# Input split of the first MLP's chunk 0 moved to GpSimd, and TensorE's order of hidden blocks around the end of attention

### Which function is being tuned?

```python
# attention, B=4, H=8, S=576, D=64
decay = cum[:, :, :, None] - cum[:, :, None, :]          # cum = cumsum(log f)
scores = np.where(causal, -1e9, q @ k.T / sqrt(D) + decay)
attn = np.exp(scores - scores.max(-1)); attn = attn / (attn.sum(-1) + 1e-9)
x = (attn @ v) as [B * S, H * D]                          # 2304 x 512
# first MLP, w_in 512 x 2048, w_out 2048 x 512
h = x @ w_in
x = np.maximum(0.01 * h, h) @ w_out
# second MLP, w2_in 512 x 1024, w2_out 1024 x 512
h = x @ w2_in
solu = h * softmax(h)
out = ((solu - mean) / sqrt(var + 1e-6) * g_ln) @ w2_out
```

### Which lines change?

GpSimd makes both parts of chunk 0's input, right after it has split the first half of the last pair's `v`; ScalarE and VectorE no longer do so. TensorE does `hidden` of block 0 ahead of the last transposes of the last pair, and block 1 between the two halves of the last weighing. The last reciprocals are turned after that weighing, into banks 4 and 5. In chunk 0 `hidden` is issued three blocks ahead of `project`.

```diff
@@ -284,6 +284,8 @@
         FIRST_COLS = ((0, 2 * P), (2 * P, S))
+        last_rows = bank[:, 4:6, :].rearrange("p a b -> p (a b)")[:, 0:S]
+
         def turned_view(k, i):
             n = P if i < QB - 1 else LAST
@@ -495,10 +497,22 @@
                 nc.gpsimd.tensor_tensor(v_hl[hh][:, :, D:2 * D], v_raw[hh][:], f32(v_hl[hh][:, :, 0:D]), ALU.subtract
                                         ).then_inc(v_lo, 1)
+            def first_chunk():
+
+                pool.wait_ge(x_done, PPB)
+                for k in range(KD):
+                    nc.gpsimd.tensor_scalar(xh[0][:, k, :], xT[:, k, 0:CH], 1.0, 1.0, ALU.mult, ALU.mult).then_inc(xs_hi, 1)
+                for k in range(KD):
+                    pool.wait_ge(xs_hi, k + 1)
+                    nc.gpsimd.tensor_tensor(xl[0][:, k, :], xT[:, k, 0:CH], f32(xh[0][:, k, :]), ALU.subtract
+                                            ).then_inc(xs_lo, 1)
+
             def pair(hp):
                 known = isinstance(hp, int)
                 for hh in range(2):
                     split_v(hp, hh, known and hp == 0)
+                    if known and hp == PAIRS - 1 and hh == 0:
+                        first_chunk()
                     if not (known and hp == PAIRS - 1):
                         split_qk(hp + 1, hh, False)
@@ -628,8 +642,6 @@
                         exp(hp, k + AHEAD)
                     elif not last:
                         exp(hp + 1, k + AHEAD - STEPS)
-                    if last and k >= STEPS - KD:
-                        chunk_hi(0, 0, k - STEPS + KD)
             act.wait_ge(consts, 5)
             act.wait_ge(dve_consts, 5)
@@ -638,7 +650,6 @@
             pair(0, True, False)
             with act.Fori(1, PAIRS - 1) as hp:
                 pair(hp, False, False)
-            act.wait_ge(x_done, PPB)
             pair(PAIRS - 1, False, True)
             spread_rinv(PAIRS - 1)
             copy_low(PAIRS - 1, 0, 1)
@@ -833,11 +844,11 @@
                     dve.wait_ge(rinv_spread, hp)
                 nc.vector.reciprocal(rinv[:, :, 0:QB], sums_e[:, :, 0:QB]).then_inc(rinv_done, 1)
-            def normalise(hp, pair_offset):
+            def normalise(hp, pair_offset, row):
                 dve.wait_ge(rinv_row, hp + 1)
                 dve.wait_ge(o_done, 4 * hp + 4)
-                nc.vector.tensor_tensor(xflat[:, bass.ds(pair_offset, S)], rinv_rows, o_pair[:], ALU.mult
+                nc.vector.tensor_tensor(xflat[:, bass.ds(pair_offset, S)], row, o_pair[:], ALU.mult
                                         ).then_inc(x_done, 1)
             def offset(hp):
@@ -865,12 +876,10 @@
                     if k == 7 and not first:
                         if not last:
                             dve.wait_ge(sc_ready, STEPS * hp + STEPS + 2)
-                        normalise(hp - 1, offset(hp - 1))
+                        normalise(hp - 1, offset(hp - 1), rinv_rows)
                     if k == 8:
                         combine(hp, 0, 0)
                     lower(hp, k)
-                    if last and k >= STEPS - KD:
-                        chunk_lo(0, 0, k - STEPS + KD)
             dve.wait_ge(consts, 5)
             for k in range(AHEAD):
@@ -882,7 +891,7 @@
             combine(PAIRS - 1, 0, 1)
             combine(PAIRS - 1, 1, 0)
             combine(PAIRS - 1, 1, 1)
-            normalise(PAIRS - 1, offset(PAIRS - 1))
+            normalise(PAIRS - 1, offset(PAIRS - 1), last_rows)
             def split_wout(n):
@@ -1039,14 +1048,14 @@
                                                sc[i][0:rows, P * j:P * j + P], ident[0:rows, 0:rows])
                 last.then_inc(turned, 1)
-            def turn_rinv(hp):
+            def turn_rinv(hp, row):
                 pe.wait_ge(rinv_spread, hp + 1)
                 for i in range(QB):
                     rows = P if i < QB - 1 else LAST
                     if rows < P:
                         pe.sem_inc(waited)
-                    turned_rinv = nc.tensor.transpose(rinv_rows[:, P * i:P * i + rows],
+                    turned_rinv = nc.tensor.transpose(row[:, P * i:P * i + rows],
                                                       rinv_wide[0:rows, i, :, :].rearrange("p h d -> p (h d)"),
                                                       ident[0:rows, 0:rows])
                 turned_rinv.then_inc(rinv_row, 1)
@@ -1075,17 +1084,37 @@
                 if j == last_key:
                     last.then_inc(pv_done, 1)
+            def hidden(cn, p, n, first):
+                s = NF * cn + n
+                if first:
+                    pe.wait_ge(win_lo, n + 1)
+                if n == 0:
+                    pe.wait_ge(xs_lo, KD * cn + KD)
+                if not (first and n < 4):
+                    pe.wait_ge(h_act, s - 3)
+                elif n == 0:
+                    pe.wait_ge(sc_read, STEPS * PAIRS)
+                elif n == 2:
+                    pe.wait_ge(x_done, PAIRS - 1)
+                o = bank[:, hidden_bank(n), 0:CH]
+                passes = [(w, x, k) for k in range(KD) for w, x in ((winh, xh[p]), (winl, xh[p]), (winh, xl[p]))]
+                for m, (w, x, k) in enumerate(passes):
+                    last = mm(o, w[:, n, k, :], x[:, k, :], start=(m == 0), stop=(m == len(passes) - 1))
+                last.then_inc(h_ready, 1)
+
             def pair(hp, first, last):
                 for k in range(STEPS):
                     if k == 6 and not first:
                         pe.wait_ge(sc_read, STEPS * hp + STEPS - 1)
-                        turn_rinv(hp - 1)
+                        turn_rinv(hp - 1, rinv_rows)
                     if k == STEPS - 1 and not first and not last:
                         pe.wait_ge(x_done, hp)
                     if k < STEPS - AHEAD:
                         scores(hp, k + AHEAD)
                     elif not last:
                         scores(hp + 1, k + AHEAD - STEPS)
+                    if last and k == STEPS - 1:
+                        hidden(0, 0, 0, True)
                     turn(hp, k, first)
                     for half, j in WEIGHED[k % QB]:
                         if k >= QB:
@@ -1106,31 +1135,15 @@
             with pe.Fori(1, PAIRS - 1) as hp:
                 pair(hp, False, False)
             pair(PAIRS - 1, False, True)
-            pe.wait_ge(x_done, PAIRS - 1)
             for parts in WEIGHED[:2]:
                 for half, j in parts:
                     weigh(PAIRS - 1, 1, half, j)
-            turn_rinv(PAIRS - 1)
+            hidden(0, 0, 1, True)
             for parts in WEIGHED[2:]:
                 for half, j in parts:
                     weigh(PAIRS - 1, 1, half, j)
-
-
-            def hidden(cn, p, n, first):
-                s = NF * cn + n
-                if first:
-                    pe.wait_ge(win_lo, n + 1)
-                if n == 0:
-                    pe.wait_ge(xs_lo, KD * cn + KD)
-                if not (first and n < 4):
-                    pe.wait_ge(h_act, s - 3)
-                elif n == 2:
-                    pe.wait_ge(x_done, PAIRS)
-                o = bank[:, hidden_bank(n), 0:CH]
-                passes = [(w, x, k) for k in range(KD) for w, x in ((winh, xh[p]), (winl, xh[p]), (winh, xl[p]))]
-                for m, (w, x, k) in enumerate(passes):
-                    last = mm(o, w[:, n, k, :], x[:, k, :], start=(m == 0), stop=(m == len(passes) - 1))
-                last.then_inc(h_ready, 1)
+            turn_rinv(PAIRS - 1, last_rows)
+
             def project(cn, n, first):
@@ -1139,7 +1152,7 @@
                 if first:
                     pe.wait_ge(wout_lo, n + 1)
                     if n == 0:
-                        pe.wait_ge(o_done, 2 * HEADS)
+                        pe.wait_ge(x_done, PAIRS)
                 elif n == 0:
                     pe.wait_ge(x2_act, 2 * cn)
                     pe.wait_ge(x2_dve, 2 * cn)
@@ -1161,7 +1174,12 @@
                     elif not first:
                         project(cn - 1, NF - 1, False)
-            chunk(0, 0, True)
+            hidden(0, 0, 2, True)
+            for n in range(NF):
+                if n + 3 < NF:
+                    hidden(0, 0, n + 3, True)
+                if n < NF - 1:
+                    project(0, n, True)
             pe.wait_ge(wout_lo, NF)
             for cn in range(1, CHUNKS):
                 chunk(cn, cn % 2, False)
```

### Where does the old version spend its time?

One profiled execution on the slowest core, in us unless ns is written; L12 is line 12 of the kernel. 1 busy time (PEld: TensorE's weight loads), 2 busy tenths in 40 slices (PEclk: granted clock), 3 DMA queues, 4 the chain that ended last, 5 costly groups with the idle time before them and its releaser, 6 DMA issues.

```text
span 836.1 us, 15280 instructions
## 1 busy us (share of the span) xinstructions
PE 820.7 (98%) x4796; PEld 750.6 (90%) x4796; DVE 539.2 (64%) x1227; ACT 384.2 (46%) x873; POOL 259.7 (31%) x272
## 2 busy tenths in 40 slices
PE   6999999999999999999999999999999999999998
PEld 4888888888799999999999999999998888888886
DVE  6788888988888644344334334434445888888872
ACT  6898999999911111111111111111115556666643
POOL 5887878787665100000000000000354311111100
PEclk9999999999989999999999999999999999999999
DMA  7656566565344300000000000000040333333431
GB/s 172 155 152 165 148 156 152 152 155 149 90 116 130 90 26 1 1 1 1 1 1 1 1 1 1 1 0 1 28 149 26 123 116 128 133 136 125 136 139 51
DMA packets 57354, 69.19 MB, mean 83 GB/s; under 512 B 23456, under 2 KB 40480, under 8 KB 57312
## 3 DMA queue, kind: packets, MB, share of 16 engines
q1 hardware_dynamic: 57312, 68.62, 29.0%
HBM read 54.89 MB, written 13.71 MB: 82 GB/s over the span
## 4 chain that ended last, share of the span: by engine, by line
PE 94%; ACT 1%; POOL 1%; DMA 1%; issue 1%; DVE 1%; SPq 0%; ACTq 0%; POOLq 0%; DVEq 0%
PE bank L1132 24%; PE bank L1148 16%; PE bank L1184 10%; PE bank L1152 8%; PE bank L1073 8%; PE bank L1206 8%; PE bank L1038 6%; PE bank L1025 4%; PE bank L1021 4%; PE bank L1209 4%; PE bank L1049 1%; PE bank L1024 1%; DMA qk_raw<-in_qkT 1%; POOL w2outl L543 1%; DMA cum_scratch<-gate_cum 0%
## 5 line engine op out<-in xcount | busy, mean ns | idle before, releaser
L655 ACT ACTIVATE slope_h<-bank 128x384 f32<-128x384 f32 x96 | 47.3, 493 | 327.1 <-PE bank L1132 327.1
L900 DVE TENSOR_TENSOR g<-bank,slope_h 128x384 f32<-128x384 f32 x96 | 53.5, 557 | 202.8 <-ACT slope_h L655 202.8
L1132 PE MATMUL bank<-xh,winh 128*128 128x384 f32 x384 | 128.8, 335 | 0.0
L1132 PE MATMUL bank<-xh,winl 128*128 128x384 f32 x384 | 128.6, 335 | 0.0
L1132 PE MATMUL bank<-xl,winh 128*128 128x384 f32 x384 | 128.6, 335 | 0.0
L1148 PE MATMUL bank<-gh,woutl 128*128 128x384 f32 x384 | 128.3, 334 | 0.0
L1148 PE MATMUL bank<-gh,wouth 128*128 128x384 f32 x384 | 128.3, 334 | 0.0
L517 POOL TENSOR_SCALAR w2inh<-win_raw 128x512 fp32r<-128x512 f32 x8 | 5.6, 703 | 320.8 <-PE bank L1132 319.0
L581 ACT ACTIVATE sc<-sc,negmax 128x128 f32<-128x128 f32 (+4 forms) x160 | 96.2, 601 | 11.1 <-DVE negmax L799 9.9
L799 DVE CUSTOM_DVE_ANT_0 sc<-bank,dec 128x128 f32<-128x128 f32 (+4 forms) x160 | 86.2, 538 | 19.1 <-PE bank L1038 10.9
L805 DVE TENSOR_TENSOR ptl<-bank,pth 128x128 fp32r<-128x128 f32 (+4 forms) x160 | 76.9, 481 | 10.0 <-ACT pth L590 9.0
(11 more groups left out here) (109 smaller groups left out, 1758.2 us busy)
## 6 DMA issues: line engine op xcount, KB each, us to landing
qk_raw<-in_qkT SPq DMA_DIRECT2D x64, 288.0 KB, 4.3
dec<-cum_scratch SPq DMA_DIRECT2D x31, 288.0 KB, 3.3
y_scratch<-yq SPq DMA_DIRECT2D x17, 512.0 KB, 2.6
yT<-y_scratch SPq DMA_DIRECT2D x68, 128.0 KB, 2.8
win_raw<-in_w_in SPq DMA_DIRECT2D x24, 256.0 KB, 3.0
wout_raw<-in_w_out SPq DMA_DIRECT2D x18, 256.0 KB, 2.7
out_x<-o_t SPq DMA_DIRECT2D x18, 256.0 KB, 2.9
v_raw<-in_v SPq DMA_DIRECT2D x32, 128.0 KB, 3.0
```

The costliest lines, as they stand in the source:

```text
L1132: last = mm(o, w[:, n, k, :], x[:, k, :], start=(m == 0), stop=(m == len(passes) - 1))
```

### How long did it take before?

| | |
|---|---|
| median of 3 runs | 837.13 us |
| profiled execution, its time / its span | 837.94 us / 836.1 us |
| TensorE matmul busy | 820.7 us, 98% of the span |
| VectorE busy | 539.2 us, 64% |
| ScalarE busy | 384.2 us, 46% |
| GpSimd busy | 259.7 us, 31% |
| chain that ended last | TensorE 94% |
| busy in slices 9 to 13 of 40, tenths: TensorE / VectorE / ScalarE / GpSimd | 9 9 9 9 9 / 8 8 6 4 4 / 9 9 9 1 1 / 8 7 6 6 5 |

### What happened to the run time?

Change in run time: -0.45%.

| | before | changed |
|---|---|---|
| median | 837.16 us (836.70 to 837.30, 6 runs) | 833.84 us (831.73 to 834.19, 6 runs) |
| ratio | | 0.9955, 95% interval 0.9944 to 0.9967 |
| profiled execution, time / span | 837.94 / 836.1 us | 834.19 / 832.4 us |
| TensorE matmul busy | 820.7 us | 818.5 us |

A forecast was written before the change was run, and what follows sets the result against it. TensorE was taken to bound everything from 235.08 us to the end of the chunks; two hidden blocks done early save 4.2 us, about 2.8 us clock and 1.4 us filled hole. Forecast 833.3 us, range 832.2 to 835.8 us.

The forecast's parts named there:

- The sum: At project of block 0, starting about 240.2 us as before: 12 hidden blocks left and not 14, 2 x 2.08 = 4.2 us less.
- two hidden blocks that fill the holes: Last pair: one hidden block (2.08 us at full clock) into TensorE's hole, a second into the last weighing.
- give back part: Last pair: ScalarE and VectorE lose eight pieces, returning part of the last transposes' delay to about 229.8 us; no size given.
- the half clock up to 237 us: Last pair: about six microseconds at 0.50 after TensorE's holes; at full clock the weighing's 2.43 us become about 1.25 us.
- 2.8 us: Clock share of the 4.2 us: turning, weighing and 24 hidden matmuls took 9.0 us for some 6.2 us of work.
- GpSimd's bill: Last pair: about 6.2 us for all eight pieces on GpSimd; first weight block ready near 227.7 us, 1.5 us later.
- it cost nothing: Last pair: transposes wait for the hidden block until about 229.8 us, yet the weighing ends near 235.1 us, as now.
- The first g: Chunk 0: stays about 3.1 us behind the last normalisation, ready at 240.0 us as now; blocks 2 and 3 fill TensorE.
- The other side: Last pair: clock falls all the same, ScalarE and VectorE held two to three microseconds more, 838.5 us; slower by over 0.2%: 0.04.

### Why was the prediction right in its time and wrong in what carries it?

| kernel | time | from the mark to the end |
|---|---|---|
| before | 836.9 us, and 837.48 us beside the order alone | 612.15 us |
| TensorE's order alone (hidden blocks issued three ahead of `project` and not one, all behind the last turning) | 838.41 us | 614.38 us |
| throwaway matmuls in the two holes alone | 835.36 us | 610.74 us |
| split on GpSimd alone | 833.25 us | 608.78 us |
| split and three ahead, both blocks behind the last turning | 832.89 us | 608.69 us |
| the whole change | 833.84 and 832.07 us | 607.63 and 607.68 us |
| the whole change with one ahead | 838.55 us | 614.14 us |

The mark is ScalarE's first high part of the last pair's second head; counting from it leaves the start of the kernel out, which differs between executions: in some the clock is at half for about three and a half microseconds soon after 20 us, which costs some 2 us. The third column is of the profiled execution, which for the order alone is 0.8 us slower than the median and for the throwaway matmuls 0.7 us faster.

**The main cause of the 3.3 us is the move of eight small pieces, the split of chunk 0's input, off ScalarE and VectorE.** With it alone the kernel took 833.25 us where the kernel before took 836.9 us beside it; with TensorE's new order but the pieces left where they were it took 838.41 us (837.48 us for the kernel before beside it), and with the pieces moved as well 832.89 us. The last pair goes at the pace of VectorE and ScalarE. Without the pieces the hole of TensorE ahead of the last transposes is 0.20 us and not 1.13 us, the one around the turned reciprocals shrinks from 1.01 us to 0.12 and 0.15 us, the last weighing begins 2.3 us sooner, and it runs at full clock, 1.43 us and not 2.43 us.

Two holes of TensorE are meant below: before the change it stood idle in the last pair for 1.13 us ahead of the last transposes (to 228.43 us) and for 1.01 us ahead of the turned reciprocals (230.23 to 231.24 us). Its clock was at half from about 230.2 to 237.0 us.

- *The time.* 833.3 us was forecast, in 832.2 to 835.8 us; 833.84 us was measured. The sum has 4.2 us to be saved, the forecast time 3.8 us; from the mark it was 4.5 us. That the median lies in the range is in part luck: four of its six executions had the low clock near the start, and the two without it and all four of a second series took 831.73 to 832.28 us, five of these six below the range. Against 836.9 us, the median of the kernel before, that is some 5 us. In the first profile 0.8 us of it was hidden by a later arrival at the mark (224.77 against 223.95 us), which the change has no part in: the second profile of the same kernel got there at 222.52 us.
- *What carries the gain.* The prediction put all 4.2 us down to two hidden blocks that fill the holes, and let the unloading of ScalarE and VectorE only "give back part" of a delay. That step failed. The unloading alone is worth 3.4 us, since it all but closes the holes by itself. Placing the blocks early and issuing three ahead adds 1.1 us, and only together: three ahead with the blocks behind the last turning is 608.69 us, as good as nothing over 608.78 us, and the early blocks with one ahead are 6.5 us slower than the whole change, 4.1 us of it in one wait for the first g and the rest by the clock that falls in it. What the early blocks would bring without the unloading was not run: block 0 needs all eight pieces, and before the change the last of them was ready only at 231.83 us.
- *The clock.* That the half clock up to 237 us goes was right: 1.00 in the changed kernel. By the traces it belongs to the first hole: it came at about 230.2 us, as the second hole only began; and with the pieces moved and both blocks behind the last turning, where the first hole is 0.20 us and one of 1.13 us is left in the second's place, it did not come. That this is worth 2.8 us was a sum of TensorE's time and not of the kernel's: with throwaway matmuls in the holes, and nothing else changed, the clock stayed at 1.00 and the kernel gained 1.4 us. The other half was taken by VectorE: it had 1.10 us of its own last piece ahead of the sum that the weighing waits for, brought the first g 0.4 us after TensorE was ready for it, and its low part of g came so late that the first `project` took 2.54 us and not 2.10 us. One execution of the kernel before, of 35 in two series, has a mean clock of 1.00 and took 834.79 us where the other twelve of its series took 836.75 to 837.86 us. It has no trace, so that these 2 to 3 us are the price of the fall is likely and not shown.
- *GpSimd's bill.* 6.2 us for the pieces were estimated and 5.8 us measured; the first weight block came at 227.96 us where 227.7 us was said. The last transposes began at 230.4 us behind the block, and it cost nothing, as forecast: with both blocks behind the last turning the time from the mark is 1.1 us longer. The block is work that TensorE has to do anyway.
- *The first g.* It was to stay 3.1 us behind the last normalisation: 237.25 to 240.42 us, 3.2 us. `project` of block 0 began at 240.51 us where 240.2 us was said, with four blocks done.
- *The other side.* The way to a loss that was named, the clock falling all the same (838.5 us), did not happen in the changed kernel. It did where the order was changed and the split was not, and the time there was 838.41 us.

VectorE lost time beside GpSimd, too. With the split alone, the low part of g, which has two inputs in SBUF, took 1.53 us while GpSimd split `w_in` (235.60 to 237.05 us); the same operation took 0.56 us in the kernel before, at 239.98 us with GpSimd idle. That is part of why VectorE's g's come late there. It is not GpSimd's new pieces that cost this, but the earlier time of g: with throwaway matmuls in the holes, and the split left on VectorE, the low part of g took 1.52 us as well, beside GpSimd's split of `w_in`. The low parts of the last pair, which have one input in PSUM, took as long beside GpSimd's new pieces as without them (0.42 us for 128x256 and 0.69 us for 128x512 in both kernels). The Trainium skill, "SBUF — State Buffer", section "Who interferes with whom", has a VectorE operation with two SBUF inputs contend with a GpSimd operation that reads SBUF, and one with at most one SBUF input not, outside the modes that take both ports. By that rule, the traces agree.

### What carries over to other kernels?

Where a stage goes at the pace of the elementwise engines, take work off them before looking for something to put into TensorE's holes: here the first brought 3.4 us and the second 1.1 us. Work that an engine issues earlier is a gain only if it also finds work for the time that this opens later on: the two early blocks without the blocks ahead made the kernel 5.4 us slower than the split alone. And price a fallen clock by the wait that ends last in its stage, not by TensorE's sum: filling the holes alone gave 1.4 of 2.8 us.

### What did the runs show of the hardware?

Added TensorE work can be a gain by itself. Twelve throwaway matmuls in two holes of 1.1 and 1.0 us kept the granted clock at 1.00 and made the kernel 1.4 us shorter.

The fall comes some time after the hole, while TensorE may already be at work again. Before the change the first hole ended at 228.43 us, TensorE worked until 230.23 us, and the granted clock went from 1.00 (229.50 to 230.00 us) over 0.67 (230.00 to 230.50 us) to 0.50. With the order alone the first hole ended at 226.91 us, TensorE worked until 228.70 us, and the clock went from 1.00 (228.00 to 228.50 us) over 0.74 (228.50 to 229.00 us) to 0.50. In both, the second hole began only with the fall. Where the whole change was run with one block ahead, TensorE waited 4.10 us for the first g, from 233.52 us, and the clock fell near 236.5 us, inside that wait.

The clock also falls between 21 and 22.5 us in some executions and not in others of the same kernel. First the changed kernel in its first profile, then the run with both blocks behind the last turning:

```profile
20.00:30.00 10.00, 8.32 (x55) 7.37 (x55) 5.75 (x21) 6.33 (x19) 8.46 (x11) 0.83 0.54 126
```

```profile
20.00:30.00 10.00, 9.04 (x70) 7.94 (x71) 7.43 (x28) 8.46 (x25) 8.97 (x11) 1.00 0.61 144
```

TensorE had waited for GpSimd's split of the next head's q, 2.09 us in the first and 1.47 us in the second; in the kernel before it waited 1.39 us and its clock fell as well (0.50 from 22 to 25 us). With the split alone it waited 1.19 us and the clock fell; in the second profile of the changed kernel it waited 1.52 us and the clock did not. So the length of that one wait does not decide it, and what does was not settled. In the last pair, holes of about 0.4 and 1.13 us (kernel before and order alone) were followed by the fall; holes of about 0.4, 0.2 and 1.13 us (both blocks behind the last turning, with the pieces moved) were not. The Trainium skill, "TensorE: Matmul & The Clock Gate", section "What's actually happening", says that "the default state is throttled, and activity releases the throttle"; the traces agree in that the clock came back each time while TensorE worked without a break, near 237 us before the change.
